# Values of two attention units in one visit, VectorE normalising first, more dummy products, and added blocks kept in PSUM

**Trace summary.** The page is one execution under the profiler, slowest core; times in us unless marked ns, Lnnn a source line. Parts: engine busy times, 40 slices in busy tenths (PEclk is TensorE's granted clock), DMA queues, the critical chain, the costliest instruction groups (busy, mean ns, idle before and its releaser), DMA issues.

```text
span 1632.6 us, 24995 instructions
## 1 busy us (share of the span) xinstructions
PE 1618.8 (99%) x8423; PEld 1437.6 (88%) x8423; DVE 1043.3 (64%) x1721; ACT 670.8 (41%) x1369; POOL 719.9 (44%) x490
## 2 busy tenths in 40 slices
PE   9999999999999999999999999999999999999999
PEld 6877778998998898899899899899889988989988
DVE  6676577566566566876556656678655668565663
ACT  4565423343344344344334334434434434433432
POOL 3554104445345345444544534544444454453451
PEclk9999999999999999999999999999999999999999
DMA  4543301221221221212122122122121213212211
GB/s 134 162 142 115 105 1 53 78 79 51 77 77 51 77 77 52 78 53 78 56 73 77 51 77 77 51 77 78 52 77 53 77 53 113 81 53 77 77 52 39
DMA packets 71376, 121.01 MB, mean 74 GB/s; under 512 B 5952, under 2 KB 18816, under 8 KB 71296
## 3 DMA queue, kind: packets, MB, share of 16 engines
q1 hardware_dynamic: 70720, 117.89, 21.7%
q10 hardware_dynamic: 576, 2.10, 0.4%
HBM read 116.83 MB, written 3.15 MB: 73 GB/s over the span
## 4 chain that ended last, share of the span: by engine, by line
PE 91%; DVE 6%; issue 1%; ACT 1%; DMA 0%; POOL 0%; DVEq 0%; SPq 0%; ACTq 0%
PE y_ps L922 10%; PE y_ps L921 10%; PE y_ps L920 10%; PE h_ps L920 10%; PE h_ps L922 10%; PE h_ps L921 10%; PE x_ps L922 4%; PE x_ps L920 4%; PE x_ps L921 4%; PE pt_ps L922 2%; PE s_ps L922 2%; PE s_ps L920 2%; PE pt_ps L921 2%; PE pt_ps L920 2%; PE s_ps L921 2%; PE x_ps L673 1%
## 5 line engine op out<-in xcount | busy, mean ns | idle before, releaser
L1322 POOL TENSOR_TENSOR w_lo<-stage,w_hi 128x1024 fp32r<-128x1024 f32 x88 | 222.9, 2553 | 385.9 <-ACT w_hi L1317 385.9
L1303 POOL TENSOR_TENSOR w_ops<-stage,w_ops 128x512 fp32r<-128x512 f32 x176 | 231.3, 1325 | 339.8 <-ACT w_ops L1298 339.8
L1675 DVE SCALAR_TENSOR_TENSOR hh_lo<-work,hh_hi 128x384 fp32r<-128x384 f32 x264 | 265.1, 1009 | 95.3 <-ACT hh_hi L1597 54.7
L922 PE MATMUL y_ps<-w_hi,hh_lo 128*128 128x512 f32 x704 | 274.9, 390 | 0.0
L921 PE MATMUL y_ps<-w_lo,hh_hi 128*128 128x512 f32 x704 | 274.7, 390 | 0.0
L920 PE MATMUL y_ps<-w_hi,hh_hi 128*128 128x512 f32 x704 | 274.6, 390 | 0.0
L1569 ACT ACTIVATE work<-h_ps 128x384 f32<-128x384 f32 x88 | 43.3, 492 | 459.5 <-PE h_ps L922 459.5
L920 PE MATMUL h_ps<-x_sums,w_ops 128*128 128x384 f32 x528 | 176.7, 335 | 1.5 <-ACT work L1575 1.5
L921 PE MATMUL h_ps<-x_sums,w_ops 128*128 128x384 f32 x528 | 176.6, 335 | 0.0
L922 PE MATMUL h_ps<-x_sums,w_ops 128*128 128x384 f32 x528 | 176.5, 334 | 0.0
L922 PEld LDWEIGHTS y_ps<-w_hi,hh_lo 128*128 128x128 f32 x704 | 132.1, 188 | 27.7
(11 more groups left out here) (234 smaller groups left out, 3620.7 us busy)
## 6 DMA issues: line engine op xcount, KB each, us to landing
stage<-moe_w SPq DMA_DIRECT2D x88, 1024.0 KB, 5.0
k_raw<-k_twice SPq DMA_DIRECT2D x28, 256.0 KB, 2.9
v_sb<-v_windows SPq DMA_DIRECT2D x20, 256.0 KB, 3.3
q_raw<-q_twice SPq DMA_DIRECT2D x28, 128.0 KB, 3.1
result<-acc SPq DMA_DIRECT2D x12, 256.0 KB, 2.0
stage<-moe_w ACTq DMA_DIRECT2D x4, 512.0 KB, 5.5
stage<-moe_w SPq DMA_DIRECT2D x4, 512.0 KB, 6.0
k_sb<-k_windows SPq DMA_DIRECT2D x6, 256.0 KB, 2.7
```

The lines of the kernel that those rows point to most:

```text
L922: return pe.matmul(dst, w_lo, m_hi, start=False, stop=last, skip_group_check=adds_on)
L1303: pool.tensor_tensor(w1_op(i, 1), RAW_OPS[i], w1_op(i, 0).bitcast(F32), ALU.subtract).then_inc(ops_done, 1)
L1322: pool.tensor_tensor(lo, raw, hi.bitcast(F32), ALU.subtract).then_inc(w2_done, 1)
L1675: dve.scalar_tensor_tensor(quarter(hh_lo, g, f, side), source, 0.0, quarter(hh_hi, g, f, side).bitcast(F32), ALU.max, ALU.subtract).then_i ...
```

**Starting point.**

| what | value |
|---|---|
| median time | 1635.84 us |
| profiled execution: time, span | 1634.46 us, 1632.6 us |
| TensorE busy (PE) | 1618.8 us, 99% of the span |
| VectorE, ScalarE, GpSimd busy | 1043.3, 670.8, 719.9 us |
| hh_lo <- work, hh_hi on VectorE (L1675) | 264 times, 1009 ns each |
| added block into work (L1657) | 88 times, 551 ns each |
| granted TensorE clock, all 40 slices | 1.00 of full speed |
| chain that ended last | PE 91%, DVE 6%, issue 1%, ACT 1% |
| TensorE idle in 0 to 20 us, in 40 to 180 us | 3.25 us, 4.2 us |

**Task.**

```python
def _attn_ref(q, k, v, n_global, n_local):            # q, k, v: 2 x 8 x 768 x 64
    scores = scale * np.matmul(q, k.transpose(0, 1, 3, 2))
    keep = is_global | is_local                       # 8 global keys, 96 local ones
    scores = np.where(keep, scores + bias, -1e9)      # bias: -slope of the head x distance
    a = np.exp(scores - np.max(scores, axis=-1, keepdims=True))
    a = a / (np.sum(a, axis=-1, keepdims=True) + 1e-09)
    return np.matmul(a, v)

def _moe_ref(x, w_gate, w1, w2):                      # x: 1536 x 512, 8 experts, F = 1024
    P = np.exp(x @ w_gate - top)
    for _ in range(8):                                # rows, then columns, divided by their sums
        P /= P.sum(1, keepdims=True) + 1e-09
        P /= P.sum(0, keepdims=True) + 1e-09
        P *= N / E
    for e in range(E):
        out += P[:, e:e + 1] * (np.maximum(x @ w1[e], 0.0) @ w2[e])

def _moe2_ref(x, domain_probs, w1, w2):               # 4 experts, shares given as an input
    p = domain_probs / (domain_probs.sum(-1, keepdims=True) + 1e-09)
    for e in range(E):
        out += p[:, e:e + 1] * (np.maximum(x @ w1[e], 0.0) @ w2[e])
```

**Patch.** TensorE runs eleven dummy products before the first scores, and three after the scores of units 0 and 1. In the slots, every visit makes scores and turns; at every even unit it then weighs the values of two units, u-2 and u-1. VectorE normalises unit u+1 ahead of the bias of unit u+2, and ScalarE copies the turned unit and x ahead of the exponentials. In the expert halves the blocks c11 and c21 are added in place, into the PSUM banks that hold one of their terms, instead of into `work`, and TensorE's waits for these banks go by hh_done instead of added.

```diff
-    WARM_UPS = 8
+    WARM_UPS, MORE_WARM_UPS = 11, 3
...
+        def keep_warm(pe, times):
+            for i in range(times):
+                pe.matmul(h_ps[0][:, 0:P], ones[:, :], ones[:, :], start=True, stop=True)
...
-        def attention_slots(begin, finish):
+        FIRST_STEP = LEAD_UNITS + 2
+        def slots_of(step):
+            return {u - FIRST_STEP: [step(u)] for u in range(FIRST_STEP, ALL_UNITS + 1)}
+        def attention_tensor():
             def step(u):
-                def run(eng):
-                    finish(eng, u - 1)
+                def run(pe):
                     if u < ALL_UNITS:
-                        begin(eng, u)
+                        begin_tensor(pe, u)
+                    if u % 2 == 0:
+                        for v in (u - 2, u - 1):
+                            weigh_values(pe, v)
                 return run
...
+        def attention_scalar():
+            def step(u):
+                def run(act):
+                    if u + 3 in split_units:
+                        round_queries(act, u + 3)
+                    if u < ALL_UNITS:
+                        copy_turned(act, u)
+                    finish_scalar(act, u - 1)
+                    if u + 2 < ALL_UNITS:
+                        exponentials(act, u + 2)
...
+        def attention_vector():
+            def step(u):
+                def run(dve):
+                    if u + 1 < ALL_UNITS:
+                        normalise(dve, u + 1)
+                    if u + 3 in split_units:
+                        rest_of_queries(dve, u + 3)
+                    if u + 2 < ALL_UNITS:
+                        bias_and_max(dve, u + 2)
+                    finish_vector(dve, u - 1)
...
-        s1, u2_first, u4, c11, c22, c21 = (work[:, i, :] for i in range(6))
+        s1, u2_first, u4, c22 = (work[:, i, :] for i in (0, 1, 2, 4))
+        c11, c21 = chain_b, chain_c
...
-            at_least(pe, added, 6 * (q - 1) + (1 if g == 0 else 3))
+            at_least(pe, hh_done, 8 * (q - 1) + (1 if g == 0 else 4))
...
-            at_least(pe, added, 6 * (q - 1) + (5 if g == 0 else 6))
+            at_least(pe, hh_done, 8 * (q - 1) + (6 if g == 0 else 8))
...
-                    pe.wait_ge(added, 6 * q + 6)
+                    pe.wait_ge(hh_done, 8 * q + 8)
...
-            dve.tensor_tensor(c11, chain_b[g], s1, ALU.add).then_inc(added, 1)
+            dve.tensor_tensor(c11[g], chain_b[g], s1, ALU.add).then_inc(added, 1)
...
-            if g == 1:
-
-                dve.wait_ge(hh_done, 8 * q + 6)
-            dve.tensor_tensor(c21, chain_c[g], u2[g], ALU.add).then_inc(added, 1)
+            dve.tensor_tensor(c21[g], chain_c[g], u2[g], ALU.add).then_inc(added, 1)
...
             pe.wait_ge(ones_done, 1)
-            for i in range(WARM_UPS):
-                pe.matmul(y_ps[0][:, 0:P], ones[:, :], ones[:, :], start=True, stop=True)
+            keep_warm(pe, WARM_UPS)
             for u in range(2):
                 scores(pe, u)
+            keep_warm(pe, MORE_WARM_UPS)
```

More of the change, by code:

```diff
@@ L693, in lead @@
                     between(eng, u)
-        def attention_slots(begin, finish):
+        FIRST_STEP = LEAD_UNITS + 2
+        def slots_of(step):
+            return {u - FIRST_STEP: [step(u)] for u in range(FIRST_STEP, ALL_UNITS + 1)}
+        def attention_tensor():
             def step(u):
-                def run(eng):
-                    finish(eng, u - 1)
+                def run(pe):
                     if u < ALL_UNITS:
-                        begin(eng, u)
-                return run
[L704 to L707, removed]
+                        begin_tensor(pe, u)
+                    if u % 2 == 0:
+                        for v in (u - 2, u - 1):
+                            weigh_values(pe, v)
+                return run
+            return slots_of(step)
+        def attention_scalar():
[8 more added lines that the diff above has]
+                        exponentials(act, u + 2)
+                return run
+            return slots_of(step)
+        def attention_vector():
[8 more added lines that the diff above has]
+                    finish_vector(dve, u - 1)
+                return run
+            return slots_of(step)
         S = TILES * P
@@ L1538, in turn_tensor @@
             if k < 2:
-                pe.wait_ge(added, 6 * q + (1 if k == 0 else 3))
+                pe.wait_ge(hh_done, 8 * q + (1 if k == 0 else 4))
             else:
@@ L1596, in relu_c11 @@
             act.wait_ge(added, 6 * q + (1 if g == 0 else 3))
-            act.activation(quarter(hh_hi, g, 0, 0), c11, ACT.Relu).then_inc(hh_hi_done, 1)
+            act.activation(quarter(hh_hi, g, 0, 0), c11[g], ACT.Relu).then_inc(hh_hi_done, 1)
         def relu_c22(act, q, g):
@@ L1604, in relu_c21 @@
             act.wait_ge(added, 6 * q + (5 if g == 0 else 6))
-            act.activation(quarter(hh_hi, g, 0, 1), c21, ACT.Relu).then_inc(hh_hi_done, 1)
+            act.activation(quarter(hh_hi, g, 0, 1), c21[g], ACT.Relu).then_inc(hh_hi_done, 1)
         def relu_c12(act, q, g):
@@ L1703, in pass_vector @@
                 add_c11(dve, ph, q, 0, new)
-                rest_of_quarter(dve, q, 1, 0, 0, 0, c11)
+                rest_of_quarter(dve, q, 1, 0, 0, 0, c11[0])
                 add_c22(dve, q, 0)
@@ L1708, in pass_vector @@
                 add_c11(dve, ph, q, 1, new)
-                rest_of_quarter(dve, q, 4, 1, 0, 0, c11)
+                rest_of_quarter(dve, q, 4, 1, 0, 0, c11[1])
                 if more:
@@ L1715, in pass_vector @@
                 rest_of_quarter(dve, q, 5, 1, 1, 1, c22)
-                rest_of_quarter(dve, q, 6, 0, 0, 1, c21)
+                rest_of_quarter(dve, q, 6, 0, 0, 1, c21[0])
                 rest_of_quarter(dve, q, 7, 1, 1, 0, chain_a[1])
@@ L1722, in pass_vector @@
                 add_output(dve, ph, p, hf, 0, begins)
-                rest_of_quarter(dve, q, 8, 1, 0, 1, c21)
+                rest_of_quarter(dve, q, 8, 1, 0, 1, c21[1])
                 turns, ahead = begins and ph in (1, 2), ends and ph + 1 < len(PHASES)
@@ L1877, in _ @@
                 lead(pe, begin_tensor, weigh_values)
-                expert_tensor(pe, 0, together(attention_slots(begin_tensor, weigh_values), gate_tensor(True)))
+                expert_tensor(pe, 0, together(attention_tensor(), gate_tensor(True)))
             with pe.Else():
@@ L1893, in _ @@
                 lead(act, begin_scalar, finish_scalar, first_expert_scalar)
-                expert_scalar(act, 0, together(attention_slots(begin_scalar, finish_scalar), gate_scalar(),
+                expert_scalar(act, 0, together(attention_scalar(), gate_scalar(),
                                                first_half_scalar()))
@@ L1912, in _ @@
                 lead(dve, begin_vector, finish_vector, other_masks)
-                expert_vector(dve, 0, keep_output, together(attention_slots(begin_vector, finish_vector), mix_slot,
+                expert_vector(dve, 0, keep_output, together(attention_vector(), mix_slot,
                                                             gate_vector(), first_half_vector(True)))
```

**Estimate beforehand.** TensorE, busy 1618.8 of 1632.6 us, sets the end, so time can only come from the first 180 us or new waits. Terms -3 - 6 - 5 = -14 us give 1622 us, range 1614 to 1630 us.

**Effect.** The kernel needs nearly the same time, 0.39% more.

The changed kernel takes 1641.73 us (median of 21 executions, 1634.21 to 1646.61), the kernel before 1634.97 us (21 executions, 1632.25 to 1637.58). The ratio is 1.0039, 95% interval 1.0028 to 1.0049: slower by 0.4%, where 1622 us was forecast. The spread is itself a result. The mean granted clock goes from 0.989 to 0.999 from execution to execution, and the time goes with it: four executions at 0.999 take 1634.2 to 1635.6 us, thirteen at 0.993 or less take 1640.8 to 1646.6. The trace is of an execution of 1635.16 us, span 1633.4, clock 0.999.

What follows compares the result with a forecast made beforehand.

Steps and rivals of the forecast that it cites:

- VectorE normalising first: In the visits: scores wait for a bank normalise has not freed, 2.3 + 0.5 us; normalise comes 1 us earlier, -3 us.
- Dummy products: In the lead: TensorE's clock rises some 25 us earlier, about -6 us, less 1 us for the dummies themselves.
- Values in pairs: In the visits: fewer changes of kind of product on TensorE, about 0.1 us each, -6 us.
- The rival that was named: Clock not earlier, dummies delay lead 1 us, paired values hold back ScalarE's copies, 0.4 us in 19 pairs: 1640 us; slower 0.05.
- only the clock fails: In the lead: the clock does not rise earlier, the other gains stay: 1628 us; no chance of its own given.
- Added blocks in PSUM: In the expert halves: VectorE's products from `work` (1009 ns each) shorten, but TensorE waits there only 1.5 us; counted 0.

Runs made afterwards that it cites:

- the first experiments: Four runs: changed kernel with bias first, or exponentials one visit later; kernel before with dummies alone, or normalise first alone; 1635.68, 1625.21, 1626.76, 1649.61 us.

**Why the prediction was wrong.**

**Main cause of the outcome.** VectorE normalises ahead of the bias, ScalarE runs the exponentials of that bias and only behind them h_hi of the expert (the high part of its hidden block), and VectorE needs h_hi for h_lo, the rest of that block, before its next step. Normalise, which had run on VectorE beside ScalarE's exponentials, now stands in one ring with them and with the bias, h_hi and h_lo. A visit in the blocks of 256 tokens took 4.49 us by that ring where it had taken 3.4 to 3.9, and TensorE waited 14.9 us in all for the rest of the queries, which VectorE makes in the same ring. The stretch with the visits grew from 249.2 to 260.0 us. It is shown from both sides: the order alone, on the kernel before, costs 15.6 us (1649.61 against 1634.03), and the changed kernel with the exponentials moved behind h_hi, VectorE's order kept, takes 1625.21 us instead of 1641.73, with the stretch at 248.25 us. In traced executions of a whole clock (0.999 and 1.000 of full speed) that last step is worth 11.3 us (1635.16 against 1623.84); the rest of the difference of the medians goes with executions at a lower clock, told below.

**The step that failed: "VectorE normalising first, -3 us".** It priced one wait that the new order removes (scores waiting for a bank that normalise had not freed, 2.3 + 0.5 us), and that wait did go. It did not follow what then comes last. Bias became the last work of VectorE's step; its consumer on ScalarE stands in front of h_hi in ScalarE's order, and h_hi's consumer stands at the head of VectorE's next step. Both orders could be read in the kernel and the diff. The term was -3 us; alone it measured +15.6 us, and in the changed kernel's visits about +11 us net of the gain of the pairs.

**Dummy products: right in mechanism, -5 us forecast net.** The added dummies were to bring TensorE's clock up earlier in the lead. Alone they bring 1634.03 to 1626.76 us, 7.3 us, and the first expert product from 40.91 to 33.50 us. The Trainium skill's page "TensorE: Matmul & The Clock Gate" (What's actually happening) says that the throttled state is the default and that activity releases it; the trace agrees, with scores at 1.13 instead of 2.08 us from an early point on. The forecast had a clock that rises or one that does not; what it left out is that the gain is had in some executions and not in others: with the dummies alone on the kernel before, six executions took 1626.0 to 1626.9 us and four 1634.0 to 1635.7, at mean clocks of 1.000 and 0.992 to 0.993.

**Why the median lies at 1641.7 and not at 1635.** In the four executions of a nearly whole clock (0.999) the ring (about 11 us in the visits) and the dummies' 8 us, with 2 us of the blocks in PSUM, nearly cancel: 1634.2 to 1635.6 us. In thirteen of 21 executions, at a clock of 0.993 or less, the time was 1640.8 to 1646.6. Two losses of clock are on record that make such a time. One is, as far as can be read, in the lead: the kernel before with the added dummies, whose traced visits have no wait above 0.7 us, took 8 us more in the four executions at 0.992 and 0.993. The six executions of the changed kernel at the same two clocks took 1641.2 to 1644.5 us, about 7 more than the four at 0.999. The other is in the visits, behind the waits that the ring makes: one fall more went with 1.3 us in another trace of the changed kernel (1636.5 us). With the eight dummies of before the changed kernel took 1641.9 to 1646.7 us, and its trace has both: 6.2 us more in the lead, where the clock fell behind a wait of 1.58 us, and 4.1 us more in the visits, with four falls instead of one. So the likely reading is that most of the thirteen lost the clock in the lead, and that those at 0.989 to 0.991 (seven, median 1644.7 us) had more falls in the visits besides; no trace of the changed kernel itself in such an execution was had. It stays open why it was thirteen in 21 here and four in ten with the dummies alone.

**Values in pairs: -6 us forecast, about -5 us by an estimate from one pair where nothing waits.** Two visits cost 3.97 us of TensorE instead of 4.32, 0.35 us, for 14 pairs with split scores. The rival that was named, pairs that hold back ScalarE's copies, did not set the changed kernel's time (1.5 us of such waits from 60 to 182 us). Its 1640 us lies near the measured median by luck: its terms (1628 us where only the clock fails, and 0.4 us in each of 19 pairs) add up to 1635.6 us and not to 1640, and it had no ring. The waits do appear in another order: with VectorE's old order put back into the changed kernel, ScalarE waited 21.0 us for values, and the kernel came to 1635.68 us only. That these waits kept it there is likely, but was not tried by itself.

**Added blocks in PSUM: 0 forecast, -1.8 us measured.** From a product that all kernels have (at 290 us in the kernel before) to the last addition to the output the six traces with the blocks in PSUM took 1337.5 us, the three without 1339.3 to 1339.4. VectorE's rest of a rounded block took 558 ns from PSUM instead of 1024 from `work`, and TensorE's waits for ScalarE's copies (1.5 us) went; VectorE's 98 us of saved busy time were worth no more: TensorE, busy for 98% of the span, sets that stage.

**What to carry to other kernels.**

When an order is changed inside one engine, write down for each engine in turn what its next work waits for, and follow it until it comes back to the start: the sum round such a ring is a floor for the period, however idle each engine in it looks. Work that another engine needs for the next round (here h_hi) belongs ahead of work that waits for this round's last result (here the exponentials). And where times of executions spread, look at the clock of each before reading the median, and at durations of equal shapes before trusting the clock column: a gain at the start that hangs on the clock may be had in some executions only.

**What the runs showed of the hardware.**

- A wait of 2 us can cost twice, once as idle time and once as clock. In the changed kernel's trace TensorE idled 1.99 us up to 98.09, and the clock fell with it (stages of TensorE alone: us, busy us and count, granted clock, DMA share, GB/s):

```profile
97.00:98.00 1.00, 0.00 (x0) 1.00 0.09 33
98.00:99.00 1.00, 0.91 (x7) 0.93 0.00 0
99.00:100.00 1.00, 1.00 (x9) 0.50 0.65 208
```

  The sixteen records of a pair's values took 1.98 us there, 1.09 elsewhere. Other waits of 1.9 us in the same trace (up to 89.22 and 143.94) were not followed by a fall.

- The printed granted clock is 1.00 for the lead of the kernel before, while its scores take 2.08 us and later 1.13; where the clock rose and fell again, in the changed kernel with eight dummies, the same durations stand beside 0.63. In these traces durations of equal shapes tell the level, the column only from its first change on. So a mean clock of 1.000 does not prove a fast lead: of the 25 executions of the kernel before beside the first experiments, ten at 1.000 took 1632.3 to 1636.7 us, four at 0.997 took 1630.6 to 1631.9.

- VectorE's rest of the queries takes 0.42 us, but up to 1.5 us where it meets GpSimd's subtraction, and in the changed kernel it met it more often (692 ns on average, 444 before, 28 times each). VectorE and GpSimd of the changed kernel:

```profile
153.02 1.40 DVE L313 TENSOR_TENSOR q_parts<-q_raw,q_parts 64x256 fp32r<-64x256 f32 x1
```

```profile
152.88 1.26 POOL L297 TENSOR_TENSOR k_lo<-k_raw,k_hi 128x512 fp32r<-128x512 f32 x1
```

  The Trainium skill's page "SBUF — State Buffer" (SBUF: two separate sides) calls the port pair of the two engines an exclusive lock, also for a VectorE operation with two SBUF inputs against a GpSimd one that reads SBUF. The rows agree: VectorE's ends at 154.42, just behind GpSimd's end at 154.14. This work stands in the ring, so the 7 us of such lengthening (19.4 against 12.4 us) may be part of the ring's cost; how much of it reaches the end was not tried.
